# Value matmuls in four pieces a pair instead of eight, with a second buffer for the TensorE-transposed probabilities

**Profile.** The page is one execution under the profiler, slowest core; times in us unless marked ns, Lnnn a source line. Parts: engine busy times, 40 slices in busy tenths (PEclk is TensorE's granted clock), DMA queues, the critical chain, the costliest instruction groups (busy, mean ns, idle before and its releaser), DMA issues. The chain is left out here.

```text
span 891.8 us, 15630 instructions
## 1 busy us (share of the span) xinstructions
PE 861.2 (97%) x5888; PEld 678.8 (76%) x5888; DVE 436.8 (49%) x496; ACT 360.1 (40%) x671; POOL 297.0 (33%) x208
## 2 busy tenths in 40 slices
PE   4789999999999999999999999999999999999998
PEld 3566666766666766666657999999999999899997
DVE  5867877777877777878516213212212212212111
ACT  4656666666666666666414421111111111111110
POOL 3675775555775555770037520000000000000000
PEclk9999999999999999999999999999999999999999
DMA  5898888898888898985658000000000000001001
GB/s 203 221 240 223 221 221 210 239 257 219 230 210 223 233 252 226 228 218 136 154 169 285 1 1 36 1 1 36 1 1 35 0 0 35 0 0 35 1 0 36
DMA packets 47746, 112.31 MB, mean 126 GB/s; under 512 B 10336, under 2 KB 14432, under 8 KB 47712
## 3 DMA queue, kind: packets, MB, share of 16 engines
q1 hardware_dynamic: 34464, 73.30, 30.9%
q10 hardware_dynamic: 13248, 38.54, 15.8%
HBM read 50.46 MB, written 4.72 MB: 62 GB/s over the span
## 5 line engine op out<-in xcount | busy, mean ns | idle before, releaser
L540 DVE TENSOR_REDUCE neg_max<-trio 128x1 f32<-128x1152 f32 x144 | 194.3, 1349 | 70.5 <-PE trio L310 70.2
L854 DVE SCALAR_TENSOR_TENSOR hT<-trio,hT 128x384 fp32r<-128x384 f32 x96 | 53.6, 558 | 274.4 <-ACT hT L798 274.4
L431 ACT ACTIVATE probs<-trio,neg_max 128x1152 f32<-128x1152 f32 x144 | 175.4, 1218 | 20.3 <-DVE stage L550 12.4
L711 PE MATMUL trio<-w_hi,hT 128*128 128x512 f32 x576 | 179.1, 392 | 0.0
L798 ACT ACTIVATE hT<-trio 128x384 fp32r<-128x384 f32 x96 | 47.2, 491 | 306.3 <-PE trio L700 306.3
L349 PE MATMUL solo<-pT,v_keysA 128*64 128x256 f32 x576 | 160.9, 391 | 2.7 <-DMA pT<-stage 2.7
L349 PE MATMUL solo<-pT,v_keysB 128*64 128x256 f32 x576 | 160.9, 391 | 0.0
L550 DVE STREAM_TRANSPOSE stage<-probs 128x768 f32<-128x768 f32 x144 | 139.3, 968 | 25.1 <-DMA pT<-stage 24.9
L700 PE MATMUL trio<-uT_hi,w_hi 128*128 128x384 f32 x384 | 131.0, 341 | 0.0
L700 PE MATMUL trio<-uT_lo,w_hi 128*128 128x384 f32 x384 | 129.4, 337 | 0.0
L700 PE MATMUL trio<-uT_hi,w_lo 128*128 128x384 f32 x384 | 128.8, 335 | 0.0
(11 more groups left out here) (84 smaller groups left out, 1301.9 us busy)
## 6 DMA issues: line engine op xcount, KB each, us to landing
pT<-stage SPq DMA_DIRECT2D x256, 120.0 KB, 3.3
pT<-stage SPq DMA_DIRECT2D x256, 96.0 KB, 5.1
w_raw<-in_moe_w_ch_dram SPq DMA_DIRECT2D x16, 512.0 KB, 9.7
q_rawA<-in_q_dram ACTq DMA_DIRECT2D x14, 576.0 KB, 6.3
q_rawB<-in_q_dram ACTq DMA_DIRECT2D x14, 576.0 KB, 7.2
k_rawA<-in_k_dram ACTq DMA_DIRECT2D x16, 384.0 KB, 7.3
k_rawB<-in_k_dram ACTq DMA_DIRECT2D x16, 384.0 KB, 7.2
v_keysA<-in_v_dram ACTq DMA_DIRECT2D x16, 288.0 KB, 3.8
```

Source lines behind the costliest of these rows:

```text
L431: nc.scalar.activation(probs[(p + t) % 2][:, :].rearrange("p (c n) -> p c n", c=3), score_banks(p, t), ACT.Exp, bias=neg_max[:, t:t + 1], ...
L540: nc.vector.tensor_reduce(neg_max[:, t:t + 1], score_banks(p, t), XY, ALU.max, negate=True).then_inc(max_ready, 1)
L711: mm = pe.matmul(ps_acc[:, n, :], hT[:, a, f % 2, n * P:(n + 1) * P], w2[b][:, f, :], start=(f == 0 and e == 0), stop=(f == NF - 1 and e = ...
L854: nc.vector.scalar_tensor_tensor(out=hT[:, 1, f % 2, :], in0=ps_h[:, f % 2, 0:C3], scalar=0.0, in1=hT[:, 0, f % 2, :].bitcast(F32), op0=AL ...
```

**Timings so far.**

| what | value |
|---|---|
| median of 3 runs (lowest to highest) | 896.99 us (895.96 to 900.62) |
| profiled execution: its time, its span | 893.62 us, 891.8 us |
| TensorE matmuls, busy | 861.2 us (97% of the span) |
| VectorE, ScalarE, GpSimd, busy | 436.8, 360.1, 297.0 us |
| busy share of the 16 DMA engines in the attention stage, by slices | 0.8 to 0.9 in most |
| last transposes of probabilities on TensorE begin at | 439.0 us |
| 50 to 450 us: weight loads of these transposes (L328) held for ScalarE's exponentials (L431) | 26.1 us in 57 waits |
| 50 to 450 us: VectorE's block transposes (L550) held for the transfers out of `stage` | 23.0 us in 15 waits |

**Computes.**

```python
# q, k, v: (4, 8, 1152, 64); x below is the attention output as (4, 576, 512)
q_pool = q.reshape(B, H, S // 2, 2, D).mean(axis=3)            # 576 pooled queries a head
scores = D ** -0.5 * q_pool @ k.transpose(0, 1, 3, 2)           # 576 x 1152 a head
attn = softmax(scores)                                          # sum + 1e-9 below the line
x = attn @ v                                                    # heads side by side
h = x.transpose(0, 2, 1) @ U @ V                                # mixing over positions, rank 32
u = x + h.transpose(0, 2, 1)
out = u + np.maximum(u @ w_ch1, 0) @ w_ch2                      # 512 -> 2048 -> 512
```

**Change tried.** The values of the pair before are worked in steps 1, 3, 5 and 7 only: the late key tiles together with key tiles 0 and 1, then key tiles 2 to 5, for each half. The blocks that TensorE transposes go to buffers of their own, two of each half, taken in turn by pairs, and ScalarE's copy of step 0 or 4 waits for the values of two pairs before. The raw keys and the matrix U share one buffer, and U is loaded at the start of the last pair, when the last keys have been cut. After the last pair the values are also in fewer pieces.

```diff
-        u_ab = under_hidden.enter_context(nc.sbuf_tensor("u_ab", [P, NQT, 2, RR], F32))
+        k_raw_ab = under_hidden.enter_context(nc.sbuf_tensor("k_raw_ab", [P, 2, 2 * 3 * P], F32))
+        u_ab = k_raw_ab[:, :, :].rearrange("p x c -> p (x c)")[:, 0:NQT * 2 * RR] \
+            .rearrange("p (t n r) -> p t n r", t=NQT, n=2)
...
-            k_raw = [sb(f"k_raw{x}", [P, 2 * C3]) for x in "AB"]
+            k_raw = [k_raw_ab[:, x, :] for x in range(2)]
...
-            pT = [sb(f"pT{w}", [P, 4, NKT, SLOTS[w], BLOCK]) for w in range(2)]
+            pT = [sb(f"pT{w}", [P, 4, LATE_KTS, SLOTS[w], BLOCK]) for w in range(2)]
+            pT_late = [[sb(f"pT_late{w}{p}", [P, 4, NKT - LATE_KTS, SLOTS[w], BLOCK]) for p in range(2)]
+                       for w in range(2)]
...
-            VALUES_AT = {0: (0, 6, 9), 1: (0, 0, 2), 2: (0, 2, 4), 3: (0, 4, 6),
-                         4: (1, 6, 9), 5: (1, 0, 2), 6: (1, 2, 4), 7: (1, 4, 6)}
+            VALUES_AT = {1: [(0, 6, 9), (0, 0, 2)], 3: [(0, 2, 6)], 5: [(1, 6, 9), (1, 0, 2)], 7: [(1, 2, 6)]}
...
-                sp.dma_start(u_ab[:, :, :, :], moe_U).then_inc(u_in, 16)
 
                 def pair(m, p, first, last):
                     i = 2 * m + p
+                    if last:
+                        for x in range(2):
+                            sp.wait_ge(k_cut[x], PAIRS)
+                        sp.dma_start(u_ab[:, :, :, :], moe_U).then_inc(u_in, 16)
...
                     for kt in range(lo, hi):
+                        at = pT[w][:, :, kt, :, :] if kt < LATE_KTS else pT_late[w][p][:, :, kt - LATE_KTS, :, :]
...
-                        if t in VALUES_AT and not first:
-                            values(m - 1 + p, 1 - p, *VALUES_AT[t])
+                        for piece in VALUES_AT.get(t, ()) if not first else ():
+                            values(m - 1 + p, 1 - p, *piece)
                         if t == TURN_AT and not first:
                             turn_out(i - 1)
                         turn_probs(i, p, t, first)
...
-                def copy_probs(i, t, first):
+                def copy_probs(i, p, t, first):
 
                     act.wait_ge(probs_turned, tiles(i, t) + 1)
-                    if t in (0, 4) and not first:
-                        act.wait_ge(early_used, 2 * i - 1 + t // 4)
-                    to, from_ = turned(t)
+                    if t in (0, 4) and not (isinstance(i, int) and i < 2):
+                        act.wait_ge(early_used, 2 * i - 3 + t // 4)
+                    to, from_ = turned(p, t)
```

More of the change, by code:

```diff
@@ L156, in query_cols, with turned @@
                 return [(0, MIX * P), (1, 0)]
-            def turned(t):
-                return (pT[half_of(t)][:, :, LATE_KTS:NKT, SLOT[t], :],
+            def turned(p, t):
+                return (pT_late[half_of(t)][p][:, :, :, SLOT[t], :],
                         ps_probs.rearrange("p (k a n) -> p a k n", k=3, a=4))
@@ L350, in values @@
                                            v_keys[x][p][:, kt, :],
-                                           pT[w][:, :, kt, s:s + 2, :].rearrange("p a s n -> p a (s n)"),
+                                           at[:, :, s:s + 2, :].rearrange("p a s n -> p a (s n)"),
                                            start=begin, stop=end)
@@ L355, in values @@
                                            .rearrange("p (a n) -> p a n", a=2), v_keys[x][p][:, kt, :],
-                                           pT[w][:, 2 * x:2 * x + 2, kt, 2, :], start=False, stop=end,
+                                           at[:, 2 * x:2 * x + 2, 2, :], start=False, stop=end,
                                            skip_group_check=True)
@@ L403, in _ @@
                 turn_halves(PAIRS - 2)
-                values(*last, *VALUES_AT[0])
+                values(*last, 0, 6, 9)
                 for t in range(0, 2):
                     mix_low(pe, 0, t)
-                for step in range(1, 4):
-                    values(*last, *VALUES_AT[step])
+                values(*last, 0, 0, 6)
                 for t in range(2, 4):
                     mix_low(pe, 0, t)
-                values(*last, *VALUES_AT[4])
+                values(*last, 1, 6, 9)
                 for t in range(4, NQT):
                     mix_low(pe, 0, t)
-                for step in range(5, 8):
-                    values(*last, *VALUES_AT[step])
+                values(*last, 1, 0, 6)
                 pe.wait_ge(x_ready, PAIRS - 1)
@@ L515, in pair @@
                             normalise_halves(i - 2)
-                        copy_probs(i, t, first)
+                        copy_probs(i, p, t, first)
                         if t == 0 and not first:
```

**Outcome.** Run time went up by 5.2%.

The changed kernel takes 944.56 us (median of 4 runs, 939.91 to 946.91), the kernel before 896.48 us beside it: a ratio of 1.052, 95% interval 1.0468 to 1.0571. It is slower by 48 us, where the forecast of 928 us meant 31.

The account below looks back on a forecast made before the run. TensorE was taken to set the pace in the middle pairs, ScalarE's loop in steps without values. Adding 2.1 + 0.9 and saving 0.55 + 0.3 gave 2.15 us a pair, about 32 us in 15 pairs: 928 us, 916 to 936.

Parts of the forecast that it names:

- a step without values lasts as long as ScalarE's loop: First pair, without values: ScalarE copies, takes exponentials, then TensorE transposes, every 2.34 us; no long step before shortens this.
- The objection that the engines would run ahead over a long and a short step: Short steps don't wait, only fewer pieces count, time ends near 884 us; chance of faster 0.04.
- step 0 loses its cover: Step 0 loses 1.45 us of values before its transpose, which must wait for ScalarE to read the halves: another 0.9 us.
- the pieces saved: A piece of values costs about 0.05 us at its beginning, 0.1 at its end; four fewer give about 0.55 us a pair.
- the price of the three steps, 0.71 us each: Steps 2, 4 and 6 lose their filling and wait about 0.71 us each, 2.1 us.
- sum of 2.15: Loss per pair: 2.1 + 0.9 - 0.55 - 0.3 = 2.15 us, in 15 pairs about 32 us.
- 0.3 us of small waits that go away: Small waits put on the old steps, 0.3 us, counted as a saving of the change.
- the second buffers bring nothing: The second buffer was to free no wait that shows.

**Why the prediction was right on the side and too small in size.**

**The main cause.** The change gathers the values in every second of a pair's nine steps, and leaves steps 2, 4 and 6 with scores and transposes only, 1.55 us of work for TensorE. ScalarE works in one order: copy of a tile, then the exponential of the next, and only after it may TensorE transpose again. This loop takes 2.33 us where ScalarE issues no load in it, and 2.62 to 2.71 us in the middle pairs of the changed kernel, where it does; TensorE waits out the rest. With the eight pieces put back and all else of the change kept, the kernel took 895.23 us instead of 944.56. With only the exponentials of these three tiles moved ahead of the copies before them, it took 909.54 us: the order of these three holds 35 of the 48 us. These 35 us include the 13 us that the loads in the loop cost, since this order puts the loads behind the exponential too. TensorE's idle time ahead of the transposes went from 9.7 to 65.0 us.

The Trainium skill has the reason that ScalarE can't go ahead by itself: its page "PSUM — Partial Sum Buffer", section "Engine vs sequencer instructions", says that ScalarE's queue is strict FIFO. The traces agree: steps 2 and 6 fell to 1.55 and 1.59 us when the program had the exponential before the copy, and in no kernel with the copy first were they under 2.33.

**Right: a step without values lasts as long as ScalarE's loop.** The prediction read this loop off the first pair, which has no values, as 2.34 us from transpose to transpose. With the loads moved out of the odd steps, steps 2, 4 and 6 took 2.33 us each. The objection that the engines would run ahead over a long and a short step, so that the short ones don't wait and the time falls to 884 us, fell: nothing runs ahead of a copy that stands in front of the exponential.

**Right: step 0 loses its cover.** Its transpose was to wait about 0.9 us until ScalarE had scaled the turned halves, where values had filled the time; the trace shows 0.84 us in one middle pair and 0.92 in the next.

**Right: the pieces saved.** Four pieces fewer were to give 0.55 us a pair (the two ends of a piece as the prediction read them, 0.05 and 0.1 us, make 0.6). With the exponentials moved ahead, step 2 took 2.56 us with a piece of four matmuls for each head and 1.55 us without it, and no wait showed in either. Of this 1.01 us the matmuls are 4 x 0.215 = 0.86; so a piece costs 0.15 us at its two ends, four 0.6. The long steps grew by their matmuls alone (step 3 took 2.56 to 2.57 us in the last two pairs before the change and 3.42 after it, 0.85 us more for four more matmuls a head).

**Wrong: the price of the three steps, 0.71 us each.** The prediction put 2.1 us a pair on steps 2, 4 and 6 in its sum of 2.15; they cost about 3.4. (Over 15 pairs that sum leads from 897 to 929 us; 928 was stated.) This is the term that was mis-sized, in two ways. First, the loop of the first pair was taken for that of the middle pairs, and the step that failed is the sentence that ScalarE copies, takes the exponentials "and only then" TensorE transposes: the loads that ScalarE issues between the two were left out. In the middle pairs an issue in steps 1, 3 and 5 makes the next step 2.71, 2.70 and 2.62 us long instead of 2.33, 1.04 us a pair. With these issues moved to the even steps the kernel took 931.3 us instead of 944.56, 13 us less. The trace before had shown it: steps 2 and 3, each behind a load of values that ScalarE issues, took 2.70 and 2.64 us there, against 2.56 us of TensorE's own work. The prediction counted such excesses among 0.3 us of small waits that go away; in the emptied steps the same issues cost more.

Second, the idle time that the profile shows in such a step, 0.71 us, is less than what the step loses, 2.33 - 1.55 = 0.78 us, because modelled ends of matmuls reach into the gap: 0.07 us a step, 0.21 us a pair. (With the three exponentials moved ahead and no wait, the last matmul of the scores in a step 2 ends by the profile at 272.65 + 0.34 = 272.99 us, 0.07 after the next transpose has begun at 272.92.) With both misses the sum is 2.15 + 1.04 + 0.21 = 3.40 us a middle pair; the step lengths give 29.9 - 26.5 = 3.4. The two make about 1.04 x 13 + 0.21 x 15 = 17 us, the distance from the 928 us of the prediction to 944.56.

On the first of the two misses, the issue in the loop, the Trainium skill, page "DMA: Bandwidth & Descriptors", section "Issuing engines are not separate DMA queues", says that the sequencer's time to initiate a DMA is usually small relative to the DMA itself. The trace agrees on the ratio, 0.34 us of issue beside 6.1 us (median) until a load of keys lands; but the landing hides behind other work, and the issue stands in the loop that sets the pace.

**Right: the second buffers bring nothing.** With them and the old schedule of eight pieces the kernel took 895.23 us, 0.9975 (0.9948 to 1.0002) of the time before.

**What is left.** With the three exponentials ahead, the kernel is still 1.25% slower than before (0.71 to 1.79%). Its trace shows TensorE waiting in step 0 (for the scaling) and 0.69 us in step 4 (for a copy behind an exponential that waited for VectorE's maximum); a kernel without these waits wasn't run. That such a kernel would gain from the fewer pieces their 0.6 us a pair is a reading of the step lengths, and not shown by a run.

**What to carry to other kernels.**

Work on TensorE that needn't be done at a fixed place can cover the time in which TensorE would wait for another engine. Before such work is gathered into fewer places, compare what remains in the emptied steps (here 1.55 us) with the shortest round trip through the other engines (here 2.33 us). Take that round trip from the same stage and the same loop body, with everything that stands in the program between its instructions, DMA issues too. An engine that works in program order, and copies one step's result before it computes for the next, ties the two steps together. Putting the computation first removes that tie, but look at who waits for the copy: with the exponential first in all nine steps instead of three, the kernel took 932.79 us and not 909.54.

**What the runs showed of the hardware that was not expected.**

**A DMA issue on ScalarE mostly cost less where the pair is unrolled.** The first two and the last two pairs stand in the program one by one; the twelve between them run in a loop. In the first pair of the kernel before, the issue starts with the copy and the exponential is held up by little; timeline of ScalarE there:

```profile
29.64 0.49 ACT L441 ACTIVATE pT<-solo 128x384 f32<-128x384 f32 x1 [0.64 <-PE solo L328]
29.65 0.34 ACTq L474 DMA_DIRECT2D q_rawA<-in_q_dram  x1
30.12 1.22 ACT L431 ACTIVATE probs<-trio,neg_max 128x1152 f32<-128x1152 f32 x1
```

The issue begins 0.01 us after the copy, and the exponential 0.48 us after it, 0.09 more than without an issue (0.39). In a middle pair of the changed kernel, inside the loop, the issue began 0.21 us after the copy (256.95 to 257.16) and the exponential 0.76 us after it, 0.37 more. In the last two pairs of the changed kernel, unrolled too, a step 2 after such an issue took 2.41 to 2.44 us instead of 2.71. One step speaks against it: step 2 of the second pair, unrolled as well, took 2.75 us, with the exponential 0.80 us after the copy. That addresses taken from the loop's register cost the difference is a guess that was not tried.

**TensorE's clock fell to half behind two short waits in a row, but not each time.** With the exponential ahead in every step, TensorE waited 1.34 and 0.84 us within step 0. In pair 8 (the first is pair 0) the granted clock then read 0.50, that is 1.2 GHz, in a stretch of step 1 that should have been its busiest: matmuls of the values came 0.43 us apart instead of 0.215. This happened in 8 of the 13 pairs from 2 to 14. In the other five the clock read 1.00 behind waits of the same size, as in pair 4, where step 1 took 3.87 us (timeline of TensorE, the turned halves and the transposes of steps 0 and 1):

```profile
129.83 0.66 PE L383 MATMUL solo<-ident,oT 128*128 128x64 f32 x4 [1.34 <-ACT pT_late L446]
...
131.33 0.55 PE L334 MATMUL solo<-ident,probs 128*128 128x128 f32 x3 [0.85 <-ACT X L469]
...
135.20 0.55 PE L334 MATMUL solo<-ident,probs 128*128 128x128 f32 x3
```

What decides between the two was not tried. In the changed kernel, with one wait of 0.84 to 1.08 us in each of steps 0, 2, 4 and 6, the clock read 1.00 throughout the middle pairs.
